# Retention state's product in 64x64 pieces, and two weight slabs loaded and split later

## The diff under test

The state is kept as 128 x 4 x 64, without zero blocks, and `from_state` becomes 8 matmuls of 64x64, one for each head. For odd pairs the two heads' halves land swapped in PSUM, so that the four pieces of two pairs lie on different rows and columns of the array; `ps_y` takes two banks for it. The gate's weights are loaded with the same swap, and ScalarE's copy of the rows puts it right, in three instructions instead of one. The copy of the state is one instruction instead of two. `route` gets a further wait, since ranks now share a bank with it. Slabs 2 and 3 of the first block are loaded when the first gather has landed, not when the rows are sent. In every expert block, ScalarE's `fill(2)` moves from behind part 0 to behind part 3, and VectorE's two half splits of that slab from behind parts 1 and 3 to behind parts 4 and 6.

```diff
-        ps_y = ps[:, 2, :].rearrange("p (r n) -> p r n", r=NP)
+        ps_y = ps[:, 2:4, 0:2 * P].rearrange("p i (r n) -> p i r n", r=2)
...
-        state = sb("state", [P, NP, P], F32)
+        state = sb("state", [P, NP, D], F32)
...
             send_rows(NT - 1)
-            sp.wait_ge(row_sent[(NT - 1) % 4], 16 * NT // 4)
+            for r in range(2):
+                sp.wait_ge(slots_landed[r], 16)
             for j in (2, 3):
                 sp.dma_start(stage[:, j, :], slabs[j * P:(j + 1) * P, :]).then_inc(slab_landed[j], 16)
...
             def copy_state(t):
                 act.wait_ge(state_ready, with_state(t))
-                act.wait_ge(state_zero, 1)
-                for lo in (0, D):
-                    nc.scalar.activation(state[lo:lo + D, :, lo:lo + D], ps_state[lo:lo + D, :, :], ACT.Copy
-                                         ).then_inc(state_copied, 1)
+                nc.scalar.activation(state[:, :, :], ps_state, ACT.Copy).then_inc(state_copied, 1)
...
                 act.wait_ge(rows_ready, t + 1)
-                nc.scalar.activation(x_rows[:, i, :], ps_rows, ACT.Copy).then_inc(rows_copied, 1)
+                to = x_rows[:, i, :].rearrange("p (a i h d) -> p a i h d", i=2, h=2, d=D)
+                rows_ = ps_rows.rearrange("p (a i h d) -> p a i h d", i=2, h=2, d=D)
+                nc.scalar.activation(to[:, :, 0], rows_[:, :, 0], ACT.Copy)
+                nc.scalar.activation(to[:, :, 1, 0], rows_[:, :, 1, 1], ACT.Copy)
+                nc.scalar.activation(to[:, :, 1, 1], rows_[:, :, 1, 0], ACT.Copy).then_inc(rows_copied, 1)
...
                     hidden_part(f)
                     if f:
                         hidden_hi(f - 1)
-                    if f == 0:
+                    if f == 3:
                         fill(2)
...
                     hidden_sum(f)
                     if f:
                         hidden_lo(f - 1)
-                    if f in (1, 3):
-                        half = slice(f // 2 * SLAB // 2, (f // 2 + 1) * SLAB // 2)
+                    if f in (4, 6):
+                        half = slice((f - 4) // 2 * SLAB // 2, (f - 2) // 2 * SLAB // 2)
                         dve.wait_ge(hi_done, RING * i + 1)
                         done = nc.vector.tensor_tensor(w_lo[:, 2, half], stage[:, 2, half],
                                                        w_hi[:, 2, half].bitcast(F32), ALU.subtract)
-                        if f == 3:
+                        if f == 6:
                             done.then_inc(split_done, 1)
...
+            def y_part(r, hp):
+                at = (hp + r) % 2 * D
+                return ps_y[at:at + D, r % 2, r // 2, :]
+
             def from_state(t):
-                pe.wait_ge(state_copied, 2 * with_state(t))
-                for r in range(NP):
-                    nc.tensor.matmul(ps_y[:, r, :], state[:, r, :], q_dec[t % 2][:, r, :],
-                                     start=r == 0, stop=False, skip_group_check=True)
+                pe.wait_ge(state_copied, with_state(t))
+                for r, hp, lo, hi in heads():
+                    nc.tensor.matmul(y_part(r, hp), state[lo:hi, r, :], q_dec[t % 2][lo:hi, r, :],
+                                     start=r < 2, stop=False, skip_group_check=True)
...
             def route(t):
-                pe.wait_ge(const_landed, 48)
+                pe.wait_ge(const_landed, 80)
                 pe.wait_ge(xT_ready, t + 1)
+                if t:
+                    pe.wait_ge(rank_step, t)
```

More of the change, by code:

```diff
@@ L64, in constants @@
     t = np.arange(P)
-    head = 2 * np.arange(NP)[None, :] + (np.arange(P) // D)[:, None]
-    g = gamma[head]
+    pairs, halves = np.arange(NP)[None, :], (np.arange(P) // D)[:, None]
+    g = gamma[2 * pairs + halves]
+    g_y = gamma[2 * pairs + (halves + pairs) % 2]
     def put(name, a):
@@ L70, in put @@
         out[:, lo:hi] = np.asarray(a).reshape(P, hi - lo)
-    put("odec", g[:, :, None] ** t[None, None, :] / np.sqrt(D))
+    put("odec", g_y[:, :, None] ** t[None, None, :] / np.sqrt(D))
     put("krdec", gamma[None, None, :] ** -(P * np.arange(C)[None, :, None] + t[:, None, None]).astype(float))
@@ L126, in build @@
         ps_logits = ps[:, 6, P:P + E]
-        ps_rank = ps[:, 3, 0:E]
-        ps_count = ps[:, 3, E:2 * E]
+        ps_rank = ps[:, 6, P + E:P + 2 * E]
+        ps_count = ps[:, 3, 2 * P:2 * P + E]
         ps_first = ps[:, 7, 0:4].rearrange("p (r a) -> p r a", r=2)
@@ L239, in build @@
         ones_ready = sem("ones_ready")
-        state_zero = sem("state_zero")
         q_scaled = sem("q_scaled")
@@ L359, in _ @@
             sp.dma_start(cst[:, first:], consts[:, first:]).then_inc(const_landed, 16)
-            sp.dma_start(wg[:, :, :].rearrange("p k e -> p (k e)"), w_gate).then_inc(const_landed, 16)
+            gate = w_gate.rearrange("p (a i e) -> p a i e", i=2, e=COLS)
+            wg_pairs = wg[:, :, :].rearrange("p (a i) e -> p a i e", i=2)
+            sp.dma_start(wg_pairs[:, :, 0, :], gate[:, :, 0, :]).then_inc(const_landed, 16)
+            for lo in (0, D):
+                sp.dma_start(wg_pairs[lo:lo + D, :, 1, :], gate[D - lo:2 * D - lo, :, 1, :]).then_inc(const_landed, 16)
             sp.dma_start(cap_i[:, :], capacity).then_inc(const_landed, 16)
@@ L546, in _ @@
             scale_q(1)
-            act.wait_ge(const_landed, 48)
+            act.wait_ge(const_landed, 80)
             nc.scalar.activation(before[:, :], const("before"), ACT.Copy).then_inc(before_ready, 1)
@@ L696, in _ @@
                 dve.sem_inc(s_, 1)
-            nc.vector.memset(state[:, :, :], 0.0).then_inc(state_zero, 1)
             nc.vector.memset(ones[:, :], 1.0).then_inc(ones_ready, 1)
@@ L755, in keep_y @@
                 dve.wait_ge(y_ready, t + 1)
-                nc.vector.tensor_tensor(xT[:, :, :], ps_y, odec, ALU.mult).then_inc(xT_ready, 1)
+                nc.vector.tensor_tensor(xT[:, :, :].rearrange("p (a i) n -> p i a n", i=2), ps_y,
+                                        odec.rearrange("p (a i) n -> p i a n", i=2), ALU.mult).then_inc(xT_ready, 1)
             dve.wait_ge(causal_landed, 16)
@@ L761, in _ @@
                 if t == 0:
-                    dve.wait_ge(const_landed, 48)
+                    dve.wait_ge(const_landed, 80)
                     nc.vector.tensor_copy(cap_f[:, :], cap_i[:, :])
@@ L1001, in from_chunk @@
                         pe.wait_ge(masked, 2 * t + r // 2 + 1)
-                    done = nc.tensor.matmul(ps_y[lo:hi, r, :], v_dec[t % 2][:, r * P + lo:r * P + hi],
-                                            attn[:, hp, r, :], start=chunk(t) == 0 and r == 0, stop=r == NP - 1,
+                    done = nc.tensor.matmul(y_part(r, hp), v_dec[t % 2][:, r * P + lo:r * P + hi],
+                                            attn[:, hp, r, :], start=chunk(t) == 0 and r < 2, stop=r >= 2,
                                             skip_group_check=True)
```

## The program it belongs to

```python
# q, k, v: (2, 8, 768, 64)
for t in range(S):                                 # gamma: one number per head
    state = gamma * state + einsum('bhd,bhe->bhde', k[:, :, t], v[:, :, t])
    y[:, :, t] = einsum('bhd,bhde->bhe', q[:, :, t], state) / sqrt(D)
x = y.transpose(0, 2, 1, 3).reshape(1536, 512)
expert = argmax(x @ w_gate, axis=1)                # 8 experts; a token past capacity gives 0
out = gate * (relu(x @ w1[expert]) @ w2[expert])   # 512 -> 1024 -> 512
h = relu(out @ w_in)                               # 512 -> 2048
return (h * h) @ w_out                             # 2048 -> 512
```

## Where the time went without the edit

| | |
|---|---|
| median of 3 runs | 524.64 us |
| profiled execution, its own time | 523.89 us |
| span of that execution in the profile | 522.1 us |
| TensorE busy in the span | 499.2 us (96%) |
| VectorE, ScalarE, GpSimd busy | 281.1, 267.1, 134.7 us |
| 13 to 34 us (chunks 1 to 5): TensorE busy, DMA share | 21.00 of 21.00 us, 0.95 |
| 34 to 45 us (chunks 5 to 7): TensorE busy, DMA share | 10.35 of 11.00 us, 1.01 |
| 45 to 66 us (chunks 7 to 11): TensorE busy, DMA share | 20.88 of 21.00 us, 0.71 |
| 74 to 83 us (first gather): TensorE busy, DMA share | 2.47 of 9.00 us, 0.74 |
| 91 to 260 us (expert blocks): TensorE busy, VectorE, ScalarE | 167.65 of 169.00 us, 132.22, 116.45 |
| 260 to 522 us (mostly the feed-forward): TensorE busy | 252.97 of 262.00 us |

### Its profile

The page is one execution under the profiler, slowest core; times in us unless marked ns, Lnnn a source line. Parts: engine busy times, 40 slices in busy tenths (PEclk is TensorE's granted clock), DMA queues, the critical chain, the costliest instruction groups (busy, mean ns, idle before and its releaser), DMA issues.

```text
span 522.1 us, 8938 instructions
## 1 busy us (share of the span) xinstructions
PE 499.2 (96%) x3149; PEld 436.3 (84%) x3149; DVE 281.1 (54%) x519; ACT 267.1 (51%) x426; POOL 134.7 (26%) x123
## 2 busy tenths in 40 slices
PE   6999976999999999999999999999999999999993
PEld 5888855999999999999788888888888888888882
DVE  3677873887788688778562333444333236332111
ACT  3546662857757767677553444354443337433210
POOL 1433520010010110680142221352212235122212
PEclk9999997999999999999999999999999999999998
DMA  8999535576575674785652222225223223100002
GB/s 279 288 302 343 147 128 192 213 283 231 200 281 182 260 278 160 224 241 167 221 215 97 91 82 80 106 74 222 80 80 136 87 99 111 50 0 0 0 0 80
DMA packets 20709, 82.36 MB, mean 158 GB/s; under 512 B 6609, under 2 KB 6865, under 8 KB 13521
## 3 DMA queue, kind: packets, MB, share of 16 engines
q1 hardware_dynamic: 17392, 72.63, 40.5%
q0 software_dynamic: 3008, 7.36, 3.7%
q10 hardware_dynamic: 288, 2.10, 1.1%
HBM read 75.72 MB, written 6.36 MB: 157 GB/s over the span
## 4 chain that ended last, share of the span: by engine, by line
PE 87%; DMA 4%; issue 3%; DVE 2%; ACT 1%; POOL 1%; SPq 1%; DVEq 0%; POOLq 0%; ACTq 0%
PE ps L315 49%; PE ps L335 18%; PE ps L337 9%; PE ps L1002 2%; PE ps L993 2%; PE ps L1101 2%; PE ps L985 1%; DMA slot_rows<-x_all,row_block 1%; DMA cap_i<-capacity 1%; PE ps L1029 1%; DMA x_all<-x_rows 1%; PE ps L1012 1%; PE ps L1023 1%; ACT w_hi L539 1%; POOL out L496 1%
## 5 line engine op out<-in xcount | busy, mean ns | idle before, releaser
L315 PE MATMUL ps<-w_hi,h_split 128*128 128x512 f32 x384 | 125.1, 389 | 0.0
L707 DVE TENSOR_TENSOR w_lo<-stage,w_hi 128x2048 fp32r<-128x2048 f32 x46 | 104.6, 2289 | 33.2 <-ACT w_hi L539 33.2
L315 PE MATMUL ps<-x_split,w_hi 128*128 128x512 f32 x384 | 118.3, 389 | 0.7 <-DVE x_split L928 0.7
L491 POOL TENSOR_TENSOR square<-relu 128x512 f32<-128x512 f32 x48 | 64.1, 1336 | 190.4 <-ACT relu L674 190.0
L539 ACT ACTIVATE w_hi<-stage 128x2048 fp32r<-128x2048 f32 x54 | 102.2, 1907 | 11.8 <-PE ps L315 11.8
L942 DVE TENSOR_TENSOR h_split<-square,h_split 128x512 fp32r<-128x512 f32 x48 | 33.2, 693 | 134.7 <-POOL square L491 134.7
L674 ACT ACTIVATE relu<-ps 128x512 f32<-128x512 f32 x48 | 28.6, 597 | 130.3 <-PE ps L315 130.3
L315 PEld LDWEIGHTS ps<-x_split,w_hi 128*128 128x128 f32 x384 | 72.0, 188 | 15.8 <-DVE x_split L928 1.0
L315 PEld LDWEIGHTS ps<-w_hi,h_split 128*128 128x128 f32 x384 | 72.0, 188 | 14.9
L335 PE MATMUL ps<-h_split,w_hi 128*128 128x440 f32 x256 | 80.3, 373 | 0.5 <-DVE w_lo L707 0.5
L335 PE MATMUL ps<-x_split,w_hi 128*128 128x440 f32 x256 | 79.9, 373 | 0.5 <-DVE x_split L834 0.4
(11 more groups left out here) (130 smaller groups left out, 520.2 us busy)
## 6 DMA issues: line engine op xcount, KB each, us to landing
stage<-slabs SPq DMA_DIRECT2D x54, 1024.0 KB, 4.9
y_sorted<-tiles_in SPq DMA_DIRECT2D x21, 512.0 KB, 8.8
x_all<-x_rows SPq DMA_DIRECT2D x12, 256.0 KB, 7.5
stage<-slabs ACTq DMA_DIRECT2D x2, 1024.0 KB, 11.5
y_sorted<-tiles_in SPq DMA_DIRECT2D x4, 256.0 KB, 6.0
cst<-consts SPq DMA_DIRECT2D x1, 549.0 KB, 6.5
slot_rows<-x_all,row_block POOLq DMA_INDIRECT x16, 5.2
row_next<-slot_token SPq DMA_DIRECT2D x14, 0.5 KB, 2.5
```

The costliest lines, as they stand in the source:

```text
L315: done = nc.tensor.matmul(out_ap, w[a], x[b], start=first and n == 0, stop=last and n == 2)
L491: nc.gpsimd.tensor_tensor(square[:, f % 2, :], relu[:, f % 2, :], relu[:, f % 2, :], ALU.mult).then_inc(f_square, 1)
L707: nc.vector.tensor_tensor(w_lo[:, j, :], stage[:, j, :], w_hi[:, j, :].bitcast(F32), ALU.subtract).then_inc(split_done, 1)
```

## Expected

TensorE was taken to bound the kernel wherever the change acts, except at the first gather. 524.6 us + 17 for new waits in the expert blocks - 5 for gains gave 537 us, range 530 to 541.

## On the chip

Slower: a run takes 3.8% more time than it did.

The changed kernel takes 546.08 us (median of 4 runs, 541.74 to 550.23) against 524.69 us (median of 4 runs) before: ratio 1.0382, 95% interval 1.032 to 1.0444, so 3.8% slower. The ratio is that of the fast runs and leaves out the run of 550.23 us, in which the chip was in its slower state. The profiled execution took 546.29 us, its span is 544.5 us against 522.1 us.

| us from the span's start | before | after |
|---|---|---|
| last chunk's rows copied | 67.77 | 68.01 |
| transposes of the first gather's last part begin | 82.31 | 78.76 |
| first up product begins | 85.51 | 80.65 |
| feed-forward begins | 251.55 | 273.92 |
| length of the expert blocks | 166.04 | 193.27 |

What follows compares the result with a forecast made beforehand.

Steps and rivals of the forecast that it cites:

- The wait: Start of down in each of 8 expert blocks: TensorE waits about 2.1 us for slab 2's low half, +17 us.
- added in full: Expert blocks: TensorE is busy 167.65 of 169.00 us, so any new wait there lengthens the time by its whole length.
- The gain at the first gather: First gather: it takes 7.38 us beside 2 MB of slabs; without them an estimated 3 us less.
- A gain from the state's product: Chunk chain: 0.4 us less in each of 10 chunks, part taken back by full DMA, -2 us in all.
- The prediction's two gains: Ahead of the expert blocks: 2 us from the state's product and 3 us at the first gather, together -5 us.

Runs made afterwards that it cites:

- the one profiled execution: Changed kernel with ScalarE's fill(2) put back behind part 0, VectorE's two halves left behind parts 4 and 6: 531.9 us, ratio 1.0168.

## Afterwards

### Why the direction was right and the time was not

**The main cause.** The loss is the later split of slab 2 in the expert blocks. With that move alone in the kernel before, the time rose by 4.87% (553.34 us against 527.58 us on the same chip); with it alone undone in the changed kernel, the loss of 3.8% became a gain of 0.6% (524.43 us against the same 527.58 us). TensorE, which had no idle time there, now stands 2.0 to 2.6 us at the start of each block's first down product, 16.8 us in all by the matmuls' rows, for VectorE's last half of that slab. Behind six of the eight waits its clock fell as well.

**The wait was forecast, and its size was nearly right.** The prediction followed the two in-order queues: part 3 of the up product's eight, then the fill of 1.91 us on ScalarE, then VectorE's two halves of 1.22 us with short instructions between them, and came to about 2.1 us in each of 8 blocks, with something more in the first: +17 us. Measured were 2.02 us idle in a steady block and 2.60 us in the first; from reading to reading a block without a change of the clock grew by 2.33 us, from 20.49 to 22.82 us, which makes 18.6 us in 8 blocks.

**The step that failed: what a wait costs.** "That is a new wait of about 2.1 us in each of 8 blocks ... +17 us" took the wait's own length for its price, by the rule that a new wait is "added in full". Behind six of the eight waits the granted clock fell to its lower level, 1.2 GHz; down's high-part matmuls then started 0.58 us apart instead of 0.31 us until the clock came back, and those blocks were 1.6 us longer still, which for six falls makes 9.6 us. From the first up product to the feed-forward the profile grew by 27.2 us; 18.6 and 9.6 make 28.2 us. The 1.0 us between lies in the last block, where the kernel before had two short waits of its own, 0.5 and 0.7 us, of which 0.3 us is left. With ten matmuls in place of the idle time, the steady blocks kept the full clock, and the ratio to the kernel before fell from 1.038 to 1.028 (541.83 us against 527.58 us on that chip). That the fall comes from the idle time, and not from the later split as such, is shown by this; the size in whole runs, 5.6 us, is less than the 9.6 us from the profile, and it carries the spread of both ratios.

The Trainium skill, "TensorE: Matmul & The Clock Gate", section "HAM oscillation — how this bites in real kernels", tells of this pattern: a wait in a loop can throttle the clock anew at each turn. The trace agrees on the pattern, with 6 falls in 8 turns, but the section's waits are DMA waits of 3 to 5 us, and here 2.0 us were enough. The prediction had the waits and did not ask what they do to the clock.

**The gain at the first gather was right in kind.** The prediction gave 3 us for a gather that runs without 2 MB of slabs beside it. From its first issue to its last transposes it took 4.8 us instead of 7.4 us, 2.6 us less. The experiments bear this out: 4.9 to 5.4 us in three other executions without the slabs beside it, 7.3 and 7.4 us in two with them. The first up product began 4.9 us earlier, since the gather also started 0.9 us earlier, and 1.3 us less lay between these transposes and up; TensorE's clock was granted 0.83 from 74 to 83 us before and 1.00 in this execution of the changed kernel. With the split undone, slabs and state together gained only 0.6%, about 3 us; in that kernel's profile, its longest run, the second gather now ran beside slab loads, with its last part on the chain for 7.47 us and TensorE idle for 1.09 us. Whether its other runs had this wait too is not known.

**A gain from the state's product was not shown.** The prediction took 0.4 us from each of 10 chunks and let DMA take back half, for -2 us. The product did fall, from 0.99 to 0.60 us, and nothing of it was seen at the end of the stage: the last rows were copied at 68.01 us against 67.77 us. That comparison is weak, since the same code had its last rows copied anywhere from 67.55 to 72.90 us in four executions. In the changed kernel the chain of that stage runs through a load that took 13.63 us from issue to landing, and the DMA share from 34 to 45 us was 1.01 in both kernels; that the time is given back at such a load is argued from this and not shown. The state in pieces alone took 526.2 us against 527.58 us, a ratio of 0.998 with an interval from 0.9944 to 1.0016, which holds no gain as well as the predicted one. The Trainium skill, "TensorEngine Tiling (Array Packing)", section "Key Properties", says that tiles load weights and multiply independently of each other; the trace agrees, since 16 pieces took 0.60 us where 8 full matmuls took 0.99 us (the profile counts two for each matmul of the program). The prediction's two gains made 5 us, and the blocks began 4.9 us earlier, but all of that arose at the gather and behind it: that the sums agree is luck.

### What to carry to other kernels

Work for a later step that stands in an in-order queue between the instructions of the running step has a latest place: follow the queue from there to the consumer, on every engine that the work passes, and compare with the time at which the consumer is ready. Where TensorE is otherwise never idle, price a wait in a loop as its length plus what the clock may cost behind it, and look at the granted clock for some microseconds after each wait. Do not count on a shorter product in a stage whose DMA is full: here 0.4 us in each of 10 chunks gave no gain that the runs could tell from none.

### What the runs showed of the hardware

- A wait of 2.0 to 2.6 us in a stream of matmuls that was otherwise full was enough for TensorE's clock to fall in the profiled execution of the changed kernel, not each time: six falls behind eight waits, at 1.6 us a fall. With 1.1 us of idle time in the steady blocks, the one profiled execution showed none from 100 us to 250 us. With waits of the first length filled with matmuls the clock stayed at 1.00 over the same stretch.
- The state's product took 0.60 us as 16 pieces of 64x64 on different rows and columns of the array and 0.99 us as 8 full matmuls: 0.04 us a piece against 0.12 us.
- Gathers and slab loads share the DMA: the first gather took 7.4 us from its first issue to its last transposes with 2 MB of slabs beside it and 4.8 us without (7.3 to 7.4 us and 4.8 to 5.4 us over seven profiled executions); with the slabs moved and the split put back, the last part of the second gather took 7.47 us from its issue, in the one execution profiled.
